# First three attention steps: where the neighbour products are formed and summed over heads

## The edit

In the first three steps the row-wise queries, decays and keys are no longer loaded. Decays are loaded first, then queries and keys as they are into a second buffer (the raw copy). VectorE scales the even tokens of queries and keys, and the odd queries, from the raw copy into the working buffer; ScalarE copies the odd keys there. GpSimd forms, in the layout with head elements on partitions, the products of each odd token with the one before it and of each token with itself. TensorE multiplies them by a two-column matrix of ones (`heads_of`, one column for each half of the partitions), which sums over heads' elements, and ScalarE copies the sums out. This is a new task, SUMS, of FIRST, one for each step. The values are loaded after the first weight piece.

```diff
 FIRST = []
 for n in range(LEVELS + STEPS_T - 1):
     FIRST += [(LVL, j, n - j) for j in range(STEPS_T) if 0 <= n - j < LEVELS]
+    if 2 <= n < 2 + STEPS_T:
+        FIRST.append((SUMS, n - 2, 0))
@@ load_step
+                if is_first(i, sc):
+                    sp.dma_start(A[p][0:R].rearrange("r a t -> r (a t)"), qka[sc][:, 2 * PAIRS * C:]).then_inc(step_in[p], 16)
+                    sp.dma_start(raw_of(sc).rearrange("r s t -> r (s t)"), qka[sc][:, 0:2 * PAIRS * C]).then_inc(first_raw_in[sc], 16)
+                    return
@@ load_rows
-                for to, x in ((row_of(i, sc), rows), (V[buffer_of(i, sc)], v)):
+                for to, x in ((row_of(i, sc), rows), (V[buffer_of(i, sc)], v))[int(is_first(i, sc)):]:
@@ order of the loads
-            load_rows(0, 0)
-            load_rows(0, 1)
             for n in range(len(pieces)):
@@
                 if n == 0:
                     sp.dma_start(ident[:], eye).then_inc(const_in, 16)
-                    load_rows(0, 2)
+                    for j in range(STEPS_T):
+                        load_rows(0, j)
@@ TensorE
+                elif kind == SUMS:
+                    pe.wait_ge(heads_ready, 3)
+                    pe.wait_ge(products_ready, per_step(i, sc, 1, 1))
+                    for w, x in enumerate((raw_of(sc)[:, 1], shifted_of(sc))):
+                        for a in range(PAIRS):
+                            at = w * H + 2 * a
+                            mm = pe.matmul(bank[:, at:at + 2], x[:, a * C:(a + 1) * C], heads_of[0:R, :], start=True, stop=True)
+                    mm.then_inc(sums_done, 1)
@@ ScalarE
+                elif kind == SUMS:
+                    if sc > 1:
+                        act.wait_ge(near_part, per_step(i, sc - 2, 2, 2))
+                    act.wait_ge(sums_done, per_step(i, sc, 1, 1))
+                    nc.scalar.activation(near[sc % 2][:].rearrange("p w h -> p (w h)"), bank[:, 0:2 * H], ACT.Copy).then_inc(near_ready, 1)
@@
+            def copy_odd_keys(sc):
+                act.wait_ge(first_raw_in[sc], 16)
+                nc.scalar.activation(KQ[sc][0:R, 1].rearrange("r a t -> r (a t)")[:, 1::2], raw_of(sc)[:, 1, 1::2], ACT.Copy).then_inc(k_copied, 1)
@@ VectorE
-                    dve.tensor_tensor(even, even, a, ALU.mult)
+                    if is_first(i, sc):
+                        dve.wait_ge(first_raw_in[sc], 16)
+                    dve.tensor_tensor(even, raw_of(sc)[:, :, 0::2] if is_first(i, sc) else even, a, ALU.mult)
@@
-            sums_after = {(LVL, 0, 3): 0, (LVL, 0, 4): 1, (LVL, 2, 4): 2}
@@
-                if t in sums_after:
-                    near_sums(0, sums_after[t])
@@ GpSimd
-            near_products(0, 0)
-            near_products(0, 1)
+            def shifted_products(sc):
+                odd, a = shifted_of(sc)[:, 1::2], A[sc][0:R].rearrange("r a t -> r (a t)")[:, 1::2]
+                pool.wait_ge(step_in[sc], 16)
+                pool.wait_ge(first_raw_in[sc], 16)
+                nc.gpsimd.tensor_tensor(odd, raw_of(sc)[:, 0, 1::2], a, ALU.mult).then_inc(shifted_ready, 1)
+                pool.wait_ge(shifted_ready, 2 * sc + 1)
+                nc.gpsimd.tensor_tensor(odd, odd, raw_of(sc)[:, 1, 0::2], ALU.mult).then_inc(shifted_ready, 1)
+
+            def own_products(sc):
+                pool.wait_ge(k_copied, sc + 1)
+                pool.wait_ge(shifted_ready, 2 * sc + 2)
+                pool.wait_ge(prep_ready, sc + 1)
+                nc.gpsimd.tensor_tensor(raw_of(sc)[:, 1], raw_of(sc)[:, 0], raw_of(sc)[:, 1], ALU.mult).then_inc(products_ready, 1)
+
+            shifted_products(0)
+            own_products(0)
+            shifted_products(1)
+            own_products(1)
+            shifted_products(2)
+            own_products(2)
             high_raw1(0)
             near_terms(0, 0)
             low_raw1(0)
             near_terms(0, 1)
-            near_products(0, 2)
```

More of the change, by code:

```diff
@@ L80 @@
 UNBANKED = (PREP, SCALE, NEAR)
+SUMS = "sums"
 AHEAD = 3
@@ L358, in attention_moe_program @@
         near = [sb(f"near{p}", [P, 2, H]) for p in range(2)]
+        heads_of = sb("heads_of", [P, 2])
         y_near = [sb(f"y_near{p}", [P, DM]) for p in range(2)]
@@ L454, in attention_moe_program @@
         raw1_in = [sem(f"raw1_in{n}") for n in range(RAW1)]
+        first_raw_in = [sem(f"first_raw_in{j}") for j in range(STEPS_T)]
+        k_copied = sem("k_copied")
+        heads_ready = sem("heads_ready")
+        shifted_ready = sem("shifted_ready")
+        sums_done = sem("sums_done")
         raw_split = sem("raw_split")
@@ L527, in kept @@
                 return kn_ready, per_state(i, sc, 1)
+            if kind == SUMS:
+                return near_ready, per_step(i, sc, 1, 1)
             if kind == YOUT:
@@ L555, in rows_landed, with raw_of, shifted_of @@
             if is_first(i, sc):
-                return first_rows_in[sc], 32
+                return first_rows_in[sc], 16
             return rows_in, per_step(i, sc, 32, 32 - 32 * STEPS_T)
+        def raw_of(sc):
+            return first_rows[sc][0:R].rearrange("r w e -> r (w e)")[:, 0:2 * PAIRS * C].rearrange("r (s t) -> r s t", s=2)
+        def shifted_of(sc):
+            return first_rows[sc][0:R].rearrange("r w e -> r (w e)")[:, 2 * PAIRS * C:3 * PAIRS * C]
         def tot_of(i, sc, h):
@@ L795, in task @@
                 elif kind == STATE:
+                    if is_first(i, sc):
+                        pe.wait_ge(*rows_landed(i, sc))
                     pe.wait_ge(kn_ready, per_state(i, sc, 1))
@@ L1121, in _ @@
             high_after = {(LVL, 2, 5): (3,), (TRX, 0, 0): (4,)}
+            def copy_odd_keys(sc):
+                act.wait_ge(first_raw_in[sc], 16)
+                nc.scalar.activation(KQ[sc][0:R, 1].rearrange("r a t -> r (a t)")[:, 1::2], raw_of(sc)[:, 1, 1::2], ACT.Copy).then_inc(k_copied, 1)
             act.wait_ge(step_in[0], 16)
             nc.scalar.activation(Kn[0:R, 0, 0:1], A[0][0:R, 0, 0:1], ACT.Sigmoid)
+            copy_odd_keys(0)
             spread_heads(0, 0, 0)
+            copy_odd_keys(1)
             spread_heads(0, 1, 0)
@@ L1136, in _ @@
                 if t == (LVL, 0, 0):
+                    copy_odd_keys(2)
                     spread_heads(0, 2, 0)
@@ L1273, in prepare @@
                     odd = KQ[p][0:R, 0].rearrange("r a t -> r (a t)")[:, 1::2]
-                    dve.tensor_tensor(odd, odd, tot_of(i, sc, 2)[0:R].rearrange("r a m -> r (a m)"), ALU.mult).then_inc(prep_ready, 1)
+                    dve.tensor_tensor(odd, raw_of(sc)[:, 0, 1::2] if is_first(i, sc) else odd,
+                                      tot_of(i, sc, 2)[0:R].rearrange("r a m -> r (a m)"), ALU.mult).then_inc(prep_ready, 1)
             def first_decays(sc, n):
@@ L1410, in _ @@
             nc.vector.memset(PS[:, att_bank0 + min(FIRST_BANKS):att_bank0 + ATT_BANKS, :], 0.0).then_inc(banks_clear, 1)
+            nc.vector.memset(heads_of[:], 0.0).then_inc(heads_ready, 1)
             for p in range(3):
                 nc.vector.memset(QX[p][:], 0.0)
+            dve.wait_ge(heads_ready, 1)
+            for g, rows in heads:
+                nc.vector.memset(heads_of[rows, g:g + 1], 1.0).then_inc(heads_ready, 1)
             prepare(0, 0, 0)
@@ L1597, in near_products @@
                 nc.gpsimd.tensor_tensor(row[:, 2], row[:, 2], row[:, 0], ALU.mult)
-                pool.wait_ge(qa_ready, per_step(i, sc, 1, 1))
+                pool.wait_ge(qa_ready, per_step(i, sc, 1, 1 - STEPS_T))
                 nc.gpsimd.tensor_tensor(row[:, 3], row[:, 3], row[:, 1], ALU.mult).then_inc(products_ready, 1)
@@ L1603, in near_terms @@
                 p, row = buffer_of(i, sc), row_of(i, sc)
+                if is_first(i, sc):
+                    pool.wait_ge(*rows_landed(i, sc))
                 pool.wait_ge(near_ready, per_step(i, sc, 1, 1))
@@ L1772, in _ @@
             nc.gpsimd.memset(ST[:], 0.0).then_inc(at_clear, 1)
-            near_products(0, 0)
-            near_products(0, 1)
+            for sc in range(STEPS_T):
+                nc.gpsimd.memset(shifted_of(sc)[:, 0::2], 0.0)
+            def shifted_products(sc):
[16 more added lines that the diff above has]
+            own_products(2)
             high_raw1(0)
```

## What the kernel has to compute

```python
# attention: B, H, S, D = 4, 8, 768, 48
for t in range(S):
    state = alpha[:, :, t, :, None] * state + np.einsum('bhd,bhe->bhde', k[:, :, t], v[:, :, t])
    y[:, :, t] = np.einsum('bhd,bhde->bhe', q[:, :, t], state)
x = y.transpose(0, 2, 1, 3).reshape(B * S, H * D)
# gated layer, d_ff = 1536
x = (1.0 / (1.0 + np.exp(-(x @ w_gate))) * (x @ w_val)) @ w_out
# four experts, F = 1024
p = domain_probs / (domain_probs.sum(-1, keepdims=True) + 1e-09)
for e in range(4):
    out += p[:, e:e + 1] * (np.maximum(x @ w1[e], 0.0) @ w2[e])
```

## The kernel as it stood

| what | value |
|---|---|
| median of three runs (lowest, highest) | 1359.95 us (1359.6, 1360.23) |
| the profiled execution: its own time | 1359.95 us |
| its span in the profile | 1358.1 us |
| TensorE matmul busy | 1342.4 us, 99% |
| VectorE busy | 851.9 us, 63% |
| ScalarE busy | 738.1 us, 54% |
| GpSimd busy | 966.2 us, 71% |
| granted TensorE clock, 0 to 1358 us | 1.00 |
| HBM read | 77.28 MB |

### Its profile

The page is one execution under the profiler, slowest core; times in us unless marked ns, Lnnn a source line. Parts: engine busy times, 40 slices in busy tenths (PEclk is TensorE's granted clock), DMA queues, the critical chain, the costliest instruction groups (busy, mean ns, idle before and its releaser), DMA issues.

```text
span 1358.1 us, 33187 instructions
## 1 busy us (share of the span) xinstructions
PE 1342.4 (99%) x12834; PEld 1243.5 (92%) x12834; DVE 851.9 (63%) x1362; ACT 738.1 (54%) x1502; POOL 966.2 (71%) x925
## 2 busy tenths in 40 slices
PE   7999999999999999999999999999999999999999
PEld 6898999999999999998999999999999999999998
DVE  8886656465664656245666666757675666666666
ACT  5655555464555545346555565555655555555552
POOL 6775645464555557388898989887987887877772
PEclk9999999999999999999999999999999999999999
DMA  9431312223131221002101010101030101011001
GB/s 331 128 113 57 113 57 92 78 74 96 57 112 58 92 71 44 13 13 70 37 24 47 24 47 23 47 23 46 24 116 24 47 25 46 24 35 34 23 12 70
DMA packets 42424, 83.72 MB, mean 62 GB/s; under 512 B 5824, under 2 KB 31168, under 8 KB 42304
## 3 DMA queue, kind: packets, MB, share of 16 engines
q1 hardware_dynamic: 42304, 82.01, 18.8%
HBM read 77.28 MB, written 4.72 MB: 60 GB/s over the span
## 4 chain that ended last, share of the span: by engine, by line
PE 93%; DVE 3%; issue 1%; ACT 1%; POOL 1%; DMA 1%; SPq 0%; DVEq 0%; ACTq 0%; POOLq 0%
PE PS L930 30%; PE PS L919 25%; PE PS L825 21%; PE PS L835 11%; PE PS L759 2%; PE PS L792 1%; PE PS L788 1%; DVE KQ L1259 1%; PE PS L771 1%; PE PS L776 0%; PE PS L806 0%; PE PS L801 0%; PE PS L763 0%; ACT QX L1029 0%; DMA KQ<-in_qka 0%
## 5 line engine op out<-in xcount | busy, mean ns | idle before, releaser
L1545 DVE SCALAR_TENSOR_TENSOR acc<-PS,prob,acc 128x384 f32<-128x384 f32 x360 | 221.6, 616 | 208.4 <-PE PS L930 208.4
L1029 ACT ACTIVATE QX<-KQ 48x256 f32<-48x256 f32 x288 | 120.9, 420 | 97.4 <-DVE KQ L1259 81.6
L1161 ACT ACTIVATE mixed<-PS 128x512 f32<-128x512 f32 x192 | 112.7, 589 | 89.8 <-PE PS L919 89.0
L1259 DVE TENSOR_TENSOR KQ<-KQ,TOT 112x512 f32<-112x512 f32 (+1 forms) x126 | 124.6, 1010 | 34.0 <-PE PS L771 18.1
L1386 DVE TENSOR_TENSOR hid<-PS,hid 128x384 f32<-128x384 f32 x96 | 53.2, 554 | 116.9 <-PE PS L825 104.3
L1189 ACT ACTIVATE mixed<-mixed 128x512 f32<-128x512 f32 x192 | 118.4, 617 | 0.0
L1629 POOL TENSOR_TENSOR hs1l<-hid,hs1h 128x384 fp32r<-128x384 f32 x48 | 56.9, 1186 | 69.8 <-ACT hs1h L1048 69.8
L1629 POOL TENSOR_TENSOR hs0l<-hid,hs0h 128x384 fp32r<-128x384 f32 x48 | 56.4, 1176 | 65.9 <-ACT hs0h L1048 65.9
L1188 ACT ACTIVATE H_1h<-mixed 128x512 fp32r<-128x512 f32 x32 | 20.3, 634 | 129.8 <-DVE mixed L1518 129.8
L1044 ACT ACTIVATE hid<-PS 128x384 f32<-128x384 f32 x96 | 47.2, 492 | 60.5 <-PE PS L825 55.7
L1596 POOL TENSOR_TENSOR row<-row 128x384 f32<-128x384 f32 x24 | 24.7, 1030 | 74.0 <-DMA V<-in_v 74.0
(11 more groups left out here) (536 smaller groups left out, 5002.8 us busy)
## 6 DMA issues: line engine op xcount, KB each, us to landing
row<-in_rows SPq DMA_DIRECT2D x24, 768.0 KB, 4.4
KQ<-in_qka SPq DMA_DIRECT2D x24, 672.0 KB, 4.8
rawA<-in_w SPq DMA_DIRECT2D x32, 384.0 KB, 3.0
rawB<-in_w SPq DMA_DIRECT2D x32, 384.0 KB, 3.2
V<-in_v SPq DMA_DIRECT2D x24, 384.0 KB, 4.9
out_y<-acc SPq DMA_DIRECT2D x24, 192.0 KB, 2.6
raw<-in_w_gate SPq DMA_DIRECT2D x3, 768.0 KB, 14.5
raw<-in_w_val SPq DMA_DIRECT2D x3, 768.0 KB, 12.4
```

Source lines behind the costliest of these rows:

```text
L1029: done = nc.scalar.activation(QX[p][rows, :, g, :].rearrange("d a (n t) -> d a n t", t=2 << level), right, ACT.Copy)
L1161: nc.scalar.activation(mixed[:, COPIED[g], :], PS[:, hidden_banks[HIDDEN[g]], :], ACT.Copy).then_inc(copied, 1)
L1259: dve.tensor_tensor(x, x, y, ALU.mult).then_inc(kq_ready[p], 1)
L1545: dve.scalar_tensor_tensor(out=to, in0=result, scalar=weight, in1=to, op0=ALU.mult, op1=ALU.add).then_inc(acc_ready, 1)
```

## A guess before measuring

The prediction took VectorE to bound the first 44 us. It summed -2.8 us from VectorE, about half given back by TensorE and ScalarE, to -1.4 us, so 1358.5 us, with a range of 1356.2 to 1360.6 us.

## Timing with the edit

The kernel now needs 0.87% more time.

The kernel after the change took 1372.09 us (median of six, 1366.1 to 1376.08), the kernel before beside it 1359.78 us (1359.23 to 1360.43). The ratio is 1.0087, 95% interval 1.0066 to 1.0107: about 12 us slower. The spread is part of the result: 10 us between executions where the kernel before has 1.2 us.

A forecast was written before the change was run, and what follows sets the result against it.

The forecast's parts named there:

- The saving on VectorE: First 44 us: three head sums leave VectorE, 0.93 us each, one in the chain of waits; 2.8 us saved.
- The earlier start: Split loads at about 6.3 us: decay product up to 0.4 us earlier, second transfer issued 0.4 us later.
- The summing matmuls: Eight small matmuls per step on TensorE, between level matmuls: about 1 us a step, 3 us in all.
- The strongest way to the other side: Sums' matmuls wait for GpSimd's products or delay every level behind: 3 us + 0.6 us against 2.8 us, giving 1360.8 us.
- GpSimd off the path: GpSimd's three 1 us products per step become three smaller ones at the start, where it was idle; off the path.
- The removed 2.36 MB of transfers: Row transfers of 2.36 MB go; TensorE waited for no weights, so this buys nothing directly.

## Looking back

### Why the prediction was wrong

It forecast 1358.5 us; 1372.09 us were measured. The main cause of the loss: TensorE's granted clock fell to half (1.2 GHz) at 19.1 us and stayed there until 46.4 us, in a stretch where TensorE's matmuls then became the chain. The rest is the price of the summing matmuls at full clock.

In the profiled execution the dense layer started 15.8 us late. Variants of the kernel divide this. With the idle stretches filled and seven of eight summing matmuls left out it starts at 42.82 us, 1.1 us ahead of before. With all eight (64 columns wide, and with the clock at 1.00) at 47.57 us, 4.75 us more. With the change as it is at 59.67 us, 12.1 us more, in an execution whose clock was at half for 27 us.

Whole times give the clock a smaller share, as they don't rest on one execution. Each execution has a mean clock on record; these stayed at 0.999 or above, which is at most some 4 us at half clock:

| kernel | executions | at 0.999 or above | their times |
|---|---|---|---|
| before, beside the variants | 30 | 30 | 1358.59 to 1362.27 us |
| after the change | 6 | 0 | none |
| 64 columns instead of 2 | 9 | 5 | 1363.61 to 1364.43 us |
| more fillers | 7 | 3 | 1364.2 to 1366.3 us |
| before, with 2-column matmuls added | 4 | 1 | 1363.75 us |
| one summing matmul of eight | 6 | 1 | 1357.87 us |
| more fillers and 64 columns | 4 | 3 | 1366.61 to 1367.69 us |
| more fillers and one summing matmul | 10 | 10 | 1355.65 to 1359.65 us |

The changed kernel with either edit alone, wider matmuls or more fillers, takes about 1364 us when its clock holds. An estimate from this: some 4 of the 12 us are the matmuls less what VectorE saved, and some 8 are the clock. Even without the fall the time would have been above the predicted range.

- **The saving on VectorE was about right.** The prediction took 2.8 us off VectorE for the head sums that it no longer does. With nearly all summing matmuls left out and the clock kept up the kernel took 1358.13 us against 1359.95 us, 1.8 us less, with ScalarE's new copies and more fillers included; no run isolates the saving.
- **The earlier start was right.** The prediction let the first decay product run up to 0.4 us earlier, since the loads are split. TensorE's first level starts at 8.24 us instead of 8.60 us.
- **The summing matmuls were mis-sized.** The prediction priced eight of them at about 1 us a step from four transposes that took 0.60 us. But an fp32 matmul is two instructions in the trace and a transpose is one: sixteen instructions instead of eight. Added to the kernel before at full clock, they took 1.68 us of the chain a step, 5.0 us in all against the 3 us of the text, and lengthened the span by 3.8 us. In the changed kernel itself the three groups cost about 6 us, by an estimate: 1364 us with all of them against 1358 us with one of eight, both with the clock up. The prediction charged about 1.4 us for TensorE and ScalarE together. The number of columns hardly sets the price: a group with 64 columns is busy for 2.00 us, one with 2 columns for 1.84 us. The weight loads fit it. The Trainium skill, "TensorE: Matmul & The Clock Gate", section "LDWEIGHTS (loading the stationary operand)", gives the number of weight columns over 1.2 as its ns, 107 ns for 128 columns; the chain has 105 ns for each of the sixteen instructions (1.68 us), and 219 ns at clock 0.50 (3.50 us).
- **The step that failed is that every duration was taken at full clock.** The prediction's sum has no term for TensorE's clock. Its text names the filler matmuls as part of TensorE's busy time and never asks what they hold up. It took VectorE for the bound of the first 44 us, while after the change the chain lies on TensorE alone from 16.75 to 46.38 us. The change breaks what they did in two ways. First, TensorE idles more just before: 2.6 of 7 us between 10 and 17 us instead of 0.7. The traces show two sources and don't divide them: TensorE reached its full pace at about 9 us instead of 13, so that the same 14 fillers fill 1.83 us instead of 3.36 and it waits sooner, and the third step's product on VectorE took 1.77 us beside GpSimd instead of 0.69 us. With seven of eight summing matmuls left out, the clock still fell, at 16.8 us, before any of them, for 6.8 us. Second, the 2-column matmuls: with those idle stretches filled (6.37 of 7 us busy) it fell right behind the first group of them, for 3.4 us, and again towards the end of the second, for 17 us; and put into the kernel before, with nothing else changed, they brought the mean clock to 0.993 to 0.997 in three of four executions. With both mended it held through the first 100 us. The same Trainium skill page, section "What's actually happening", says that the low clock is the default and activity lifts it. The start of these traces agrees by its durations (fillers of 0.24 us, then of 0.13 us). They also show that being busy in the profile is not enough to lift it, as TensorE was 8.00 of 8 us busy at clock 0.50 between 20 and 28 us.
- **The strongest way to the other side** in the prediction, the matmuls delaying every level, gave 1360.8 us. Added to the kernel before, such matmuls alone cost 3.8 us of span with the clock up, so it is a true part. But it leaves out the clock, and fell 11 us short.
- **GpSimd off the path** was half right. No summing matmul waited for its products. But its new work at the start ran beside VectorE's and, by the durations above, slowed it.
- **The removed 2.36 MB of transfers** were forecast to buy nothing directly; no run tests them alone.

Three things are not settled. The share of the idle stretches and of the 2-column matmuls in the 27 us cannot be divided, since each opens a fall by itself and mending either alone left falls: in four of nine executions with wider matmuls (median 1364.43 us), in four of seven with more fillers (median 1374.31 us). Why one execution of a kernel falls and the next does not is open too. And with both mended the kernel still took 1367.11 us, 3 us more than either edit alone at the same clock; the one trace has 2.3 us of idle TensorE at 100 us whose cause no row names.

### What to carry to other kernels

Before moving small sums to TensorE, count instructions and weight loads, not columns: sixteen loads of 128 columns cost 1.7 us of the chain though they yielded 16 columns. In a stretch where filler matmuls help to keep the clock up, treat the clock as a resource that the change must not use up: look for idle TensorE just ahead, and for matmuls that stream few columns for each weight load. If a kernel's executions scatter by eight times what they did before, read the granted clock in short stretches first, and compare the mean clocks of all executions before trusting the one that was profiled. And check the clock column against the duration of one repeated instruction, above all at the start.

### What the runs showed of the hardware

- TensorE can be busy without a gap and still stay at the low clock for 27 us; in the kernel after the change it was busy 19.00 of 19 us between 28 and 47 us at a mean clock of 0.52.
- TensorE began at the low clock's pace in both kernels (the same filler took 0.24 us, later 0.13 us) while the clock column read 1.00; the kernel before reached the full pace at about 13 us, the kernel after at about 9 us.
- A fall came behind idle gaps of TensorE of at most 1.4 us each (4.83 of 7 us busy before 17 us, one summing matmul of eight).
- The fall varies from one execution to the next: the same kernel took 1366.1 us at a mean clock of 0.996 and 1376.08 us at 0.989.
- A 112x512 product of two SBUF inputs on VectorE took 0.69 us alone and 0.80 to 1.77 us beside GpSimd's work on SBUF, ending 0.55 us after the GpSimd instruction under way.
- Streaming 64 columns instead of 2 lengthened a group of sixteen matmul instructions at full clock from 1.84 to 2.00 us only.
